# A retention layer and two mixing layers on TensorE: loads in another order, q's decay applied to the outputs, theta two chunks behind, and the state product as 64x64 tiles

### Which function is being tuned?

```python
# batch 2, 8 heads, 768 tokens, head size 64, model width 512
gamma = 1.0 - 2.0 ** (-5.0 - arange(H))
for t in range(S):                                   # retention
    state = gamma * state + k[t] (outer) v[t]
    y[t] = (1 / sqrt(64)) * q[t] @ state
x = y as (batch, token, 512)
theta = x @ w_theta                                  # first mixing layer
zr, zi = x * cos(theta), x * sin(theta)
u = x + w_tok_r @ zr + w_tok_i @ zi                  # over the tokens
x = u + max(u @ w_ch, 0)
h = gelu(x @ w_in); u, v = halves of h               # second mixing layer
v_s = w_sg @ (layernorm(v) * g_ln) + b_sg
out = x + (u * v_s) @ w_out
```

### Which lines change?

The queries are loaded to `q_in` and used as they are; GpSimd's multiplication of q by its decay is gone, and `scale_x` on VectorE multiplies the outputs by it on their way from PSUM to `x`. `xh` and `xl` are then made from `x`, and ScalarE's copy to `x` is gone. The heads are paired another way, so that the state product of a pair is four 64x64 matmuls in four positions of the array for each two former 128x128 ones (the state was kept with zeros off its two diagonal blocks); the outputs go to two banks. Scores and masked scores have one buffer instead of two. The state is copied by one VectorE instruction instead of two. `x_rows` and `theta` run two chunks behind the attention instead of one. The loads of the first two chunks come ahead of those of the theta weights, and three mixing weights instead of two are prepared in the loop, in later rounds of it.

```diff
-        PRE = 2
+        PRE = 3
...
-        qs = a2.take("qs", [P, 2, PAIRS, P])
-        am = a2.take("am", [P, 2, 2, PAIRS, P])
+        am = a2.take("am", [P, 2, PAIRS, P])
+        ks = a2.take("ks", [P, 2, D])
+        st = a2.take("st", [P, 2, PAIRS, HD])
+        cmask = a2.take("cmask", [P, 2, PAIRS, P])
+        qdec = a2.take("qdec", [P, DT, P])
...
+        psum = [ctx.enter_context(nc.psum_tensor(f"bank{n}", [P, 2, BANK], F32)) for n in range(0, 8, 2)]
+        banks = [psum[n // 2][:, n % 2, :] for n in range(8)]
+        bank_scores, bank_y = banks[0:2], banks[4:6]
+        bank_state, bank_xn, bank_theta = banks[2], banks[6], banks[7]
+        y = psum[2][:, :, 0:D // 2].rearrange("p r (a t) -> p a r t", t=P)
...
+        heads = [[4 * (p // 2) + 2 * r + p % 2 for p in range(PAIRS)] for r in range(2)]
+
+        def x_tile(i):
+            return x[:, :, i * P:(i + 1) * P].rearrange("p (a r) t -> p a r t", r=2)
...
-                    sp.wait_ge(q_ready, before)
+                    sp.wait_ge(y_done, before)
                 sp.dma_start(q_in[:, slot, :], qT[b, c]).then_inc(q_arrived[slot], 16)
-                if i == 0:
-                    sp.dma_start(qdec[:, :, :], q_decay).then_inc(qdec_in, 16)
-                    sp.dma_start(kdec[:, :], k_decay).then_inc(kdec_in, 16)
-                    sp.dma_start(ksdec[:, :, :], k_state_decay).then_inc(ksdec_in, 16)
...
+            sp.dma_start(kdec[:, :], k_decay).then_inc(kdec_in, 16)
             load_scores(0)
+            sp.dma_start(ksdec[:, :, :], k_state_decay).then_inc(ksdec_in, 16)
             load_values(0)
+            load_scores(1)
+            load_values(1)
             sp.dma_start(sdec[:, :, :], state_decay).then_inc(sdec_in, 16)
-            sp.dma_start(ident[:, :], identity).then_inc(ident_in, 16)
-            load_scores(1)
+            sp.dma_start(qdec[:, :, :], q_decay).then_inc(qdec_in, 16)
             for n in range(DT):
                 load_weight(n)
-            load_values(1)
-            sp.dma_start(gcol[:, :], g_ln).then_inc(late_in, 16)
-            sp.dma_start(bias[:, :], b_sg).then_inc(late_in, 16)
-            for n in range(DT, DT + PRE):
-                load_weight(n)
+            sp.dma_start(ident[:, :], identity).then_inc(ident_in, 16)
             for i in range(IN_SLOTS, NCH):
                 load_scores(i)
                 load_values(i)
+                if i == 3:
+                    for n in range(DT, DT + PRE):
+                        load_weight(n)
+                if i == 5:
+                    sp.dma_start(gcol[:, :], g_ln).then_inc(late_in, 16)
+                    sp.dma_start(bias[:, :], b_sg).then_inc(late_in, 16)
...
-                pe.wait_ge(q_ready, i + 1)
+                pe.wait_ge(q_arrived[slot], 16 * (i // IN_SLOTS + 1))
                 pe.wait_ge(kT_arrived[slot], 16 * (i // IN_SLOTS + 1))
-                if i >= 2:
-                    pe.wait_ge(masked, 2 * (i - 1))
+                if i >= 1:
+                    pe.wait_ge(masked, 2 * i)
                 for p in range(PAIRS):
                     for r in range(2):
                         rs = slice(r * HD, (r + 1) * HD)
-                        mm = pe.matmul(banks[2 * (i % 2) + r][:, p * P:(p + 1) * P], kT_in[rs, slot, p * P:(p + 1) * P],
-                                       qs[rs, i % 2, p, :], start=True, stop=True)
+                        mm = pe.matmul(bank_scores[r][:, p * P:(p + 1) * P], kT_in[rs, slot, p * P:(p + 1) * P],
+                                       q_in[rs, slot, p * P:(p + 1) * P], start=True, stop=True)
...
-                if c > 0:
                     for p in range(PAIRS):
-                        pe.matmul(bank_y[:, p * P:(p + 1) * P], st[:, (c - 1) % 2, p, :], qs[:, i % 2, p, :],
-                                  start=(p == 0), stop=False, skip_group_check=True)
+                        e, a = p % 2, p // 2
+                        for r in range(2):
+                            rs = slice(r * HD, (r + 1) * HD)
+                            pe.matmul(bank_y[r][e * HD:(e + 1) * HD, a * P:(a + 1) * P], st[rs, (c - 1) % 2, p, :],
+                                      q_in[rs, slot, p * P:(p + 1) * P], start=(a == 0), stop=False, skip_group_check=True)
                 pe.wait_ge(masked, 2 * (i + 1))
-                for p in range(PAIRS):
-                    for r in range(2):
-                        h = 2 * p + r
-                        mm = pe.matmul(bank_y[r * HD:(r + 1) * HD, p * P:(p + 1) * P],
-                                       v_in[:, slot, h * HD:(h + 1) * HD], am[:, i % 2, r, p, :],
-                                       start=(c == 0 and p == 0), stop=(p == PAIRS - 1), skip_group_check=True)
+                for r in range(2):
+                    for p in range(PAIRS):
+                        e, a, h = p % 2, p // 2, heads[r][p]
+                        mm = pe.matmul(bank_y[r][e * HD:(e + 1) * HD, a * P:(a + 1) * P],
+                                       v_in[:, slot, h * HD:(h + 1) * HD], am[:, r, p, :],
+                                       start=(c == 0 and a == 0), stop=(a == 1), skip_group_check=True)
                 mm.then_inc(y_done, 1)
...
-            for i in range(NCH + 1):
+            for i in range(NCH + 2):
                 if i < NCH:
                     scores(i)
                     if i % CHUNKS < CHUNKS - 1:
                         delta(i)
                 if i == NCH:
                     wide(phases[0], only=HEAD)
-                if i >= 1:
-                    theta(i - 1)
-                    x_rows(i - 1)
+                if i >= 2:
+                    x_rows(i - 2)
+                    theta(i - 2)
                 if i < NCH:
                     outputs(i)
...
-                act.activation(xh[:, i % 2, :], bank_y[:, :], ACT.Copy).then_inc(xh_ready, 1)
-
-            def store_x(i):
-                act.wait_ge(xl_ready, i + 1)
-                act.activation(x[:, :, i * P:(i + 1) * P], bank_y[:, :].rearrange("p (m t) -> p m t", m=DT),
-                               ACT.Copy).then_inc(x_stored, 1)
...
-            for i in range(NCH + 1):
-                if i >= 1:
+            for i in range(NCH + 2):
+                if 1 <= i <= NCH:
                     store_xh(i - 1)
-                if i >= 2:
-                    sine(i - 2)
-                if i >= 1:
-                    store_x(i - 1)
-                if i >= 2:
-                    cosine(i - 2)
-                if i >= 1:
-                    store_xn(i - 1)
-                if 1 <= i <= PRE:
-                    split_weight(i - 1)
-                if i == NCH - 2:
+                if i == 2:
+                    for n in range(DT):
+                        split_wtheta(n)
+                if i >= 3:
+                    sine(i - 3)
+                    cosine(i - 3)
+                if i >= 2:
+                    store_xn(i - 2)
+                if 5 <= i < 5 + PRE:
+                    split_weight(i - 5)
+                if i == NCH - 1:
                     for r in range(EARLY):
                         split(r)
             for n in range(PRE, YDEAD):
...
-            for slot in range(2):
-                dve.memset(st[:, slot, :, :], 0.0).then_inc(state_zeroed, 1)
+            dve.memset(st[:, 0, :, :], 0.0).then_inc(state_zeroed, 1)
...
+            def scale_x(i):
+                dve.wait_ge(y_done, i + 1)
+                if i == 0:
+                    dve.wait_ge(qdec_in, 16)
+                dve.tensor_tensor(x_tile(i), y, qdec[:, :, :].rearrange("p (a r) t -> p a r t", r=2), ALU.mult).then_inc(x_stored, 1)
...
+                if i >= 1:
+                    dve.wait_ge(y_done, i)
                 for r in range(2):
-                    src = banks[2 * (i % 2) + r][:, :].rearrange("p (m t) -> p m t", m=PAIRS)
-                    dve.tensor_tensor(am[:, i % 2, r, :, :], src, cmask[:, r, :, :], ALU.mult).then_inc(masked, 1)
+                    src = bank_scores[r].rearrange("p (m t) -> p m t", m=PAIRS)
+                    dve.tensor_tensor(am[:, r, :, :], src, cmask[:, r, :, :], ALU.mult).then_inc(masked, 1)
 
...
-                for r in range(2):
-                    rs = slice(r * HD, (r + 1) * HD)
-                    dve.tensor_tensor(st[rs, c % 2, :, rs], bank_state[rs, 0:PAIRS * HD].rearrange("p (m e) -> p m e", m=PAIRS),
-                                      sdec[rs, c, :].unsqueeze(2).broadcast_to([HD, PAIRS, HD]),
-                                      ALU.mult).then_inc(state_ready if r else state_half, 1)
+                dve.tensor_tensor(st[:, c % 2, :, :], bank_state[:, 0:PAIRS * HD].rearrange("p (m e) -> p m e", m=PAIRS),
+                                  sdec[:, c, :].unsqueeze(2).broadcast_to([P, PAIRS, HD]),
+                                  ALU.mult).then_inc(state_ready, 1)
...
-            for i in range(NCH + 1):
-                if i >= 1:
-                    split_x(i - 1)
+            for i in range(NCH + 2):
```

(136 more changed lines are left out.)

### What does the profiler show before the change?

How to read it: one execution, slowest core, us unless ns; L and a number is a source line. 1 busy time by engine, 2 the same in 40 slices (tenths; PEclk the granted TensorE clock), 3 DMA queues, 4 the chain that set the end, 5 groups by cost and what they waited for, 6 DMA issues and landing times.

```text
span 382.4 us, 5826 instructions
## 1 busy us (share of the span) xinstructions
PE 371.5 (97%) x2410; PEld 350.5 (92%) x2410; DVE 187.0 (49%) x276; ACT 124.1 (32%) x201; POOL 110.3 (29%) x82
## 2 busy tenths in 40 slices
PE   6699999999999999999999999999999999999996
PEld 4588888888999999999999998899899999999996
DVE  4656767877479234111364641551260229167514
ACT  1354635456474211112122412436226211202100
POOL 4267655531689410000024420029115000000000
PEclk9789999999999999999999999999999999999999
DMA  7963453550145210000003140004100000000314
GB/s 224 343 222 118 150 180 118 196 212 3 43 129 153 90 57 1 2 0 0 3 0 110 47 121 0 0 2 144 50 0 0 2 0 2 0 0 3 124 43 165
DMA packets 15722, 29.19 MB, mean 76 GB/s; under 512 B 2256, under 2 KB 4432, under 8 KB 15696
## 3 DMA queue, kind: packets, MB, share of 16 engines
q1 hardware_dynamic: 15696, 28.82, 23.4%
HBM read 25.67 MB, written 3.15 MB: 75 GB/s over the span
## 4 chain that ended last, share of the span: by engine, by line
PE 92%; POOL 2%; issue 2%; DMA 1%; DVE 1%; SPq 1%; ACT 1%; ACTq 0%; POOLq 0%
PE bank L453 71%; PE bank L427 10%; PE bank L402 3%; PE bank L396 2%; PE bank L366 2%; PE bank L380 2%; PE bank L415 1%; DMA q_in<-in_qT 1%; POOL wtok L819 1%; DVE ring L705 1%; POOL zr L813 0%; POOL ks L806 0%; DVE xl L672 0%; POOL qs L796 0%; ACT xh L547 0%
## 5 line engine op out<-in xcount | busy, mean ns | idle before, releaser
L453 PE MATMUL bank<-wtok,ring 128*128 128x384 f32 x576 | 100.8, 335 | 0.1
L453 PEld LDWEIGHTS bank<-wtok,ring 128*128 128x128 f32 x576 | 99.7, 188 | 0.8 <-DVE ring L705 0.6
L453 PE MATMUL bank<-wsg_hi,ring 128*128 128x384 f32 x192 | 48.8, 334 | 0.0
L819 POOL TENSOR_TENSOR win_lo<-stage,win_hi 128x512 fp32r<-128x512 f32 x8 | 13.2, 1660 | 74.6 <-ACT win_hi L602 74.6
L453 PEld LDWEIGHTS bank<-wsg_hi,ring 128*128 128x128 f32 x192 | 34.7, 188 | 0.0
L453 PE MATMUL bank<-ring,wout_hi 128*128 128x384 f32 x128 | 32.5, 334 | 0.0
L453 PE MATMUL bank<-ring,win_hi 128*128 128x384 f32 x128 | 32.5, 334 | 0.0
L453 PE MATMUL bank<-ring,wch_hi 128*128 128x384 f32 x128 | 32.5, 334 | 0.0
L453 PE MATMUL bank<-wsg_lo,ring 128*128 128x384 f32 x96 | 32.1, 334 | 0.0
L705 DVE TENSOR_TENSOR ring<-x,ring 128x768 fp32r<-128x768 f32 x16 | 16.7, 1047 | 31.3 <-ACT ring L586 31.3
L453 PE MATMUL bank<-win_hi,ring 128*128 128x512 f32 x96 | 29.9, 389 | 0.0
(11 more groups left out here) (79 smaller groups left out, 616.5 us busy)
## 6 DMA issues: line engine op xcount, KB each, us to landing
q_in<-in_qT SPq DMA_DIRECT2D x12, 256.0 KB, 3.3
kT_in<-in_kT SPq DMA_DIRECT2D x12, 256.0 KB, 4.0
k_in<-in_k SPq DMA_DIRECT2D x12, 256.0 KB, 4.2
v_in<-in_v SPq DMA_DIRECT2D x12, 256.0 KB, 2.8
outT<-x SPq DMA_DIRECT2D x16, 192.0 KB, 1.9
stage<-in_w_tok_rT SPq DMA_DIRECT2D x6, 384.0 KB, 5.2
stage<-in_w_tok_iT SPq DMA_DIRECT2D x6, 384.0 KB, 3.1
stage<-in_w_sgT SPq DMA_DIRECT2D x6, 384.0 KB, 3.1
```

Source lines behind the costliest of these rows:

```text
L453: mm = pe.matmul(banks[n][:, 0:cols], still[a], move[w], start=(k == 0 and j == 0), stop=(k == p.k - 1 and j == 2))
L819: pool.tensor_tensor(lo, stage[:, (n + DT) % STAGE, 0:src.shape[1]], hi, ALU.subtract).then_inc(w_ready, 1)
```

### What were the times without the change?

| what | before |
|---|---|
| median of 3 runs | 383.61 us (382.62 to 383.68) |
| the profiled execution's own time | 384.13 us |
| its span | 382.4 us |
| PE (TensorE matmul) busy | 371.5 us (97%) |
| DVE (VectorE) busy | 187.0 us (49%) |
| ACT (ScalarE) busy | 124.1 us (32%) |
| POOL (GpSimd) busy | 110.3 us (29%) |
| attention loop, up to the last transposes | about the first 98.7 us |
| share of PE in the chain that ended last | 92% |

### What did the forecast say?

The prediction took TensorE to bound the attention loop, with only its own work and the gaps at the loop's two ends counting. Terms -2.5 - 0.7 - 1 + 4.7 + 1 = +1.5 us gave 385.3 us, between 381.3 and 389.0.

### What happened to the run time?

Slower: a run takes 0.94% more time than it did.

The changed kernel takes 387.14 us (median of 4 runs, 386.59 to 387.31) against 383.64 us for the kernel before in the same comparison: 3.5 us slower, a ratio of 1.0094 with a 95% interval of 1.0074 to 1.0114. The span of the profiled execution grew from 382.4 to 385.3 us (2.9 us), its own time from 384.13 to 387.12 us.

The account below looks back on a forecast made before the run.

Parts of the forecast that it names:

- state product as 64x64 tiles, ten chunks: Attention loop: eight instructions of 0.89 us become sixteen at 0.61, issue-limited if array positions overlap; -2.5 us over ten chunks.
- waits for xl where a batch ends: Batches' ends in the attention loop: theta two behind removes TensorE's two short waits for xl, -0.7 us.
- start, state products left out: Loop start: scores earlier, first theta near 21 us after wtheta_lo, 3.6 us more attention work done; -1 us, low clock stays.
- waits for the split and for frac: Loop end: TensorE idles some 3.7 us before HEAD for zr's first split, last theta about 1 us for frac; +4.7 us.
- clock in HEAD: Loop end: the clock perhaps falls in the gap where TensorE stands idle, perhaps +1 us.
- wide phases: After the loop: no slack in which to give back the +4.7 us of the loop's end.
- What left GpSimd and ScalarE: Attention loop: GpSimd's product with q and ScalarE's copy to x lie off TensorE's path; removing them alone is worth nothing.

### Why the prediction had the direction right and the size too small

The forecast was a slower kernel, 385.3 us (+1.7 us); it came out at 387.14 us against 383.64 us (+3.5 us). The main cause was named and found: the first matmuls of the token mixing (HEAD, twelve of them) wait for a split of zr, the product of x with the cosine of theta, that the change placed behind x, xh, xl and zi on the other engines. After the last outputs TensorE stands still for 3.4 us there, and HEAD then takes 3.92 us instead of 2.28, most of it at half the clock. In a later comparison, in which the kernel before took 382.9 us, the changed kernel took 382.8 us with the split one round earlier and 381.3 us with HEAD one round later; and with that split put late in the kernel before, and nothing else, that one went from 382.9 to 387.2 us.

These lines of the changed kernel's windows (A:B, length, busy us of TensorE, its weight loads, VectorE, ScalarE and GpSimd with their instructions, granted clock, DMA share, GB/s) show the wait, HEAD, theta of chunk 10 and the second wait:

```profile
86.85:90.15 3.30, 0.00 (x0) 0.00 (x0) 2.60 (x5) 2.39 (x4) 0.07 (x1) 1.00 0.00 0
90.20:93.90 3.70, 3.70 (x12) 3.68 (x13) 0.54 (x1) 0.00 (x0) 1.67 (x1) 0.54 0.00 0
94.10:97.30 3.20, 3.20 (x19) 2.65 (x17) 0.00 (x0) 0.60 (x1) 0.00 (x0) 1.00 0.00 0
97.35:98.85 1.50, 0.38 (x4) 0.14 (x2) 1.36 (x2) 0.07 (x1) 0.00 (x0) 1.00 0.00 0
```

Term by term, from the two chains of waits; the measured terms are of the profiled executions, whose spans differ by 2.9 us:

| term | forecast, us | measured, us |
|---|---|---|
| state product as 64x64 tiles, ten chunks | -2.5 | -2.9 (0.89 to 0.60 each) |
| waits for xl where a batch ends | -0.7 | -0.7 |
| theta with transposes in the other order, nine rounds | 0 | -0.5 (3.41 to 3.35 each) |
| start, state products left out | -1.0 | +1.3 |
| waits for the split and for frac | +4.7 | +4.5 |
| clock in HEAD | +1.0 | +1.6 |
| wide phases | 0 | -0.3 |
| sum | +1.5 | +3.0 |

- **The step that failed is the start, the term of -1 us; it lost 1.3 us.** The forecast let the first theta begin at 21 us. In the kernel before it began at 16.50 us, so that is 4.5 us later, and what is done in exchange is the 3.6 us of attention work that the forecast named and 0.44 us of transposes, which now stand ahead of the theta. By the forecast's own times the start therefore lost 0.5 us (0.9 without the transposes) and did not gain 1: the sign was wrong, and with the right one the sum would have been +3.0 us (+3.4).
- **The first theta also came 1.5 us later than forecast**, at 22.51 us. The queries of chunk 2 were loaded from 9.35 us, when the outputs of chunk 0 had freed their buffer, and took 5.58 us to land, so that its scores began at 15.70 us. The mask of chunk 2, xl and the state then filled VectorE up to 19.0 us, 0.7 us later than a start at 21 us allows. And the four wtheta_lo passes (VectorE's split of the theta weights, for which the first theta waits) took 3.33 us and not 2.65, as one of them took 1.53 us while GpSimd was multiplying k; the others took 0.68. The granted clock was 0.50 in the first theta up to 25.2 us, and it took 4.42 us where it had taken 5.41, which gave 1.0 us back. The last 0.3 us of the 1.3 are the shorter state product of chunk 1: the table counts it as a gain, but it ran ahead of the wait and shortened nothing. With the wtheta_lo passes ahead of that mask on VectorE, TensorE's wait of 3.8 us for them was gone, chunk 2's outputs ended 2.0 us earlier, and the kernel took 383.9 us. What the order of the loads did by itself was not tried.
- **The end of the loop was right in its parts.** The chain x 0.70, xh 0.64, xl and zi 1.3, ring 0.6 gives the 3.4 us (forecast 3.7), and whole and frac gave the second wait of 1.2 us (forecast 1). HEAD one round later hides both: 8.94 us from the last outputs to the rest of the mixing instead of 15.07.
- **The clock was given as a perhaps, at 1 us, and cost 1.6.** In the three kernels with an idle stretch of 2.6 or 3.4 us ahead of HEAD (the changed one, the one with the wtheta_lo passes moved, the kernel before with the split put late), the granted clock read 1.00 in the gap and fell to 0.50, the level of 1.2 GHz, within the first microsecond of HEAD: it was 0.50 from 90.50 to 93.90 us where HEAD began at 90.19, 0.52 from 88.90 to 92.40 us where it began at 88.17, and 0.50 from 96.00 to 98.50 us where it began at 94.91. In the kernel before and in the two kernels in which TensorE had no such gap, it read 1.00 throughout HEAD. The Trainium skill, "TensorE: Matmul & The Clock Gate", section "Part 1: The HAM clock gate (the "warmup" mystery)", says that idleness takes the array from 2.4 to 1.2 GHz and activity brings it back; the traces agree.
- **The state product came to the time that was forecast.** Sixteen instructions of 64x64 took 0.60 us, as delta's sixteen take 0.61, where eight of 128x128 took 0.89. The equal times fit the forecast's reason, a limit by issue; no run tested it. The Trainium skill, "TensorEngine Tiling (Array Packing)", section "Key Properties", says that different tiles run in parallel; 16 instructions in less time than 8 of the same 128 columns agree with it. How much of this the positions give, and how much the order of the instructions, was not tried.
- **What left GpSimd and ScalarE was worth nothing in the steady rounds**, as forecast: GpSimd's busy time fell by 17.4 us, and no piece of TensorE's steady rounds but the state product, the theta order and the xl waits changed. At the start GpSimd's product with q had been on the chain of the kernel before (9.80 to 11.07 us), and the scores of chunk 1 began at 9.25 us instead of 11.13. The loads moved at the same time, and no run separates the two.

### What carries over to other kernels?

When a stage is put one round deeper, go through every consumer that stands at a fixed place of the in-order program at the loop's end and start, and add up what its input now waits for: one split of the first mixing tiles, one round later, cost 4 us here on its own. Put independent work of the bottleneck engine (here a theta) ahead of the wait rather than behind it, and count an idle stretch of TensorE at more than its length when what follows runs at half the clock. At the start, work out the whole chain in the order of each queue and each engine's program, and compare the same piece of work in both kernels: scores that began 1.4 to 1.9 us earlier in the first two rounds were followed by a first theta 6.0 us later, with 4.05 us of work in exchange.

### What did the runs show of the hardware?

With the late split in the kernel before, an idle stretch of 2.6 us was enough for the granted clock to fall, in a loop in which TensorE had waited no longer than 0.3 us at a time since 15 us. It read 1.00 in the gap itself, 0.58 in the 3.15 us behind it (0.50 from 96.00 to 98.50 us), and 1.00 again from 99.00 us, 0.3 us into the following theta. So a gap of 2.6 us cost 4.2 us (9.72 us from the last outputs to the rest of the mixing against 5.50), 1.5 of them in the twelve matmuls of HEAD.

Where a VectorE pass with two inputs from SBUF and a GpSimd product overlapped, the one that began second was the longer one. These two lines give the shortest, the middle and the longest pass (ns), the first for the kernel before, the second for the changed one:

```profile
L705 DVE TENSOR_TENSOR ring<-zr,ring x2: 678/1228/1777, 89.4 to 91.1; 128x512 fp32r<-128x512 f32 x2
...
L670 DVE SCALAR_TENSOR_TENSOR wtheta_lo<-stage,wtheta_hi x4: 679/683/1531, 19.0 to 21.7; 128x512 fp32r<-128x512 f32 x4
```

The first ring pass of the kernel before began at 89.45 us, while zr ran on GpSimd (89.22 to 90.68 us), and took 1.78 us; the second took 0.68. The third pass of wtheta_lo began at 20.23 us, while GpSimd's product for k ran (19.96 to 21.22 us), and took 1.53 us. In the changed kernel the second ring pass began at 90.05 us, 0.02 us ahead of zr: it took 0.68 us, and zr took 1.79 us instead of 1.45. The two mask passes of chunk 2, with one input from PSUM, took 0.69 and 0.68 us, though the first of them, from 16.89 us, ran half a microsecond beside GpSimd's product for k (16.34 to 17.39 us). That the overlap is the reason was not tested by a run of its own.
